# A fused attention and mixture-of-experts kernel: a new ramp, first head iteration and end of the router, and a later start of GpSimd's split

## The diff under test

Head 0 no longer has its halves moved between partitions by queues: ScalarE's queue loads them a second time from memory, already exchanged, and ScalarE makes the high parts of head 0 and head 1. The low parts of head 1 go to GpSimd, and VectorE's constants are made before the centroids. Iteration 0 gets an order of its own. GpSimd's split of head m also waits until the cap of head m-3 has been evicted. The last two heads' logits are made differently: VectorE multiplies head 14's rows with the turned router weights (`wxt`) during iteration 15, and TensorE multiplies the unnormalised output of head 15 with the weights directly (`wa`), and VectorE normalises the six times eight results; the rows of head 15 are finished by ScalarE beside the routing. The matmul of the gates is put ahead of the turn of the first block. The counts of several `keep_busy` calls are changed. In the diff a head's number is `m`, `n`, `h` or `i`.

```diff
 
         def group_of(i):
 
-            return i // 2 - 1 if i >= 2 and i % 2 == 0 else None
+            return i // 2 - 1 if 2 <= i < NH and i % 2 == 0 else None
 
         def max_place(n, j):
 
             if n == 0:
                 return (ps_w[0], ps_s, ps_o)[j % 3]
+            if n == 1:
+                return ps_w[j % 2]
             if group_of(n - 1) is not None:
                 return ps_w[(0, 0, 0, 1, 1, 0)[j]]
             return ps_w[(0, 0, 0, 1, 0, 1)[j]]
 
...
                 sp.dma_start(q1[b][0:D, :].bitcast(F32), k1[b][D:2 * D, :].bitcast(F32)).then_inc(moved[b], 16)
 
             load_kq(0)
+            sp.wait_ge(cen_loaded, 32)
             load_kq(1)
-            move(0)
             move(1)
             load_kq(2)
             for h in range(3):
                 load_v(h)
             sp.dma_start(wg[:], moe_w_gate.rearrange("(c p) e -> p c e", p=P)).then_inc(wg_loaded, 16)
+            sp.dma_start(wx[:].rearrange("p a d e -> p (a d e)"),
+                         moe_w_gate[DM - 2 * D:DM, :].rearrange("d e -> (d e)").unsqueeze(0).to_broadcast([P, 2 * D * E])
+                         ).then_inc(wx_loaded, 16)
+            sp.wait_ge(wa_set, 2)
+            sp.dma_start(wa[0:D, 0:E], moe_w_gate[DM - D:DM, :]).then_inc(wa_loaded, 16)
             chunk_from = 6
 
             def store_x(gr):
                 pool.wait_ge(kq_loaded[m % 2], 16 * (m // 2 + 1))
                 if m >= QB:
                     pool.wait_ge(s_done, T * (m - QB + 1))
+                    pool.wait_ge(cap_in, m - 2)
                 nc.gpsimd.tensor_tensor(k1[b][:], zkq[m % 2][:], zero, ALU.add).then_inc(hi_done, 1)
                 pool.wait_ge(hi_done, m - 1)
                 nc.gpsimd.tensor_tensor(k0[b][0:D, :], zkq[m % 2][0:D, :], k1[b][0:D, :].bitcast(F32), ALU.subtract)
...
                                allow_small_or_imprecise_dtypes=True)
                 nc.gpsimd.iota(tok_no[:], [[S, B], [1, T]], base=0, channel_multiplier=T,
                                allow_small_or_imprecise_dtypes=True)
+                pool.wait_ge(wx_loaded, 16)
+                nc.gpsimd.tensor_copy(wxt[:].rearrange("p a e d -> p a d e"), wx[:])
                 nc.gpsimd.memset(carry[:], 1.0)
                 nc.gpsimd.affine_select(out=below[:], in_=ones[:], compare_op=ALU.is_gt, fill=0.0,
                                         base=0, pattern=[[1, P]], channel_multiplier=-1).then_inc(pool_chain, 1)
...
                 nc.gpsimd.memset(carry[:, :, 0:1], 0.0).then_inc(router_consts, 1)
 
             pool.wait_ge(nat_m, 1)
+            pool.wait_ge(hi_first, 1)
+            nc.gpsimd.tensor_tensor(k0[1][0:D, :], zkq[1][0:D, :], k1[1][0:D, :].bitcast(F32), ALU.subtract)
+            nc.gpsimd.tensor_tensor(q0[1][D:2 * D, :], zkq[1][D:2 * D, :], k1[1][D:2 * D, :].bitcast(F32),
+                                    ALU.subtract).then_inc(lo_first, 1)
+            pool.wait_ge(lo_first, 2)
             for m in range(2, NH + 2):
+                if m == 3:
+                    pool.wait_ge(nat_m, 2)
                 if m == 5:
                     router_tables()
                 if m < NH:
                     split(m)
+                if m == 2:
+                    pool.wait_ge(nat_m, 2)
                 if m >= 2:
                     v_total(m - 2)
                 if 0 <= m - 7 < CHUNKS:
                                         w_hi[par][:, c, :].bitcast(F32), ALU.subtract).then_inc(w_ready, 1)
 
             low_chunk(1, 1, 0)
-            pool.wait_ge(x_ready, NH)
-            low_chunk(1, 1, 1)
             pool.wait_ge(tok_ready, 1)
             pool.wait_ge(x_stored, 16 * NH // 2)
             k, seen = 0, 1
 
             fetch(4)
             for q in range(1, E + 1):
-                for c in range(2 if q == 1 else 0, CHUNKS):
+                for c in range(1 if q == 1 else 0, CHUNKS):
                     low_chunk(q, q % 2, c)
                     if q == 1:
                         fetch(1)
         def _(act):
             act.dma_start(cen[:, 0, :], centroids.rearrange("h c d -> (h c) d")).then_inc(cen_loaded, 16)
             act.dma_start(cen[:, 1, :], centroids.rearrange("h c d -> (h c) d")).then_inc(cen_loaded, 16)
+            act.dma_start(stage[0:D, STAGES - 1, 0:S], qk[0][D:2 * D, :]).then_inc(zero_loaded, 16)
+            act.dma_start(stage[D:2 * D, STAGES - 1, 0:S], qk[0][0:D, :]).then_inc(zero_loaded, 16)
             act.wait_ge(cen_sq, 1)
             nc.scalar.activation(cst[:, 1:2], cst[:, 0:1], ACT.Sqrt).then_inc(cen_root, 1)
             nc.scalar.preload_act_table_set("natural_log_exp_and_others")
+            act.wait_ge(kq_loaded[0], 16)
+            nc.scalar.copy(k1[0][:], zkq[0][:]).then_inc(zero_hi, 1)
+            act.wait_ge(zero_loaded, 32)
+            nc.scalar.copy(q0[0][0:D, :], stage[0:D, STAGES - 1, 0:S]).then_inc(zero_hi, 1)
+            nc.scalar.copy(k0[0][D:2 * D, :], stage[D:2 * D, STAGES - 1, 0:S]).then_inc(zero_hi, 1)
+            nc.scalar.copy(q1[0][0:D, :], stage[0:D, STAGES - 1, 0:S]).then_inc(zero_hi, 1)
+            act.wait_ge(kq_loaded[1], 16)
+            nc.scalar.copy(k1[1][:], zkq[1][:]).then_inc(hi_first, 1)
 
             def q_mask(n):
 
...
                 act.wait_ge(pv_done, T * (h + 1))
                 if h >= 1:
                     act.wait_ge(out_full, h)
+                if h == NH - 1:
+                    nc.scalar.copy(o_sb[:, 0:HALF], ps_o[0:D + 1, 0, 0:HALF]).then_inc(o_saved, 1)
+                    nc.scalar.copy(o_sb[:, HALF:S], ps_o[0:D + 1, 1, 0:HALF]).then_inc(half_saved, 1)
+                    return
                 nc.scalar.copy(o_sb[:].rearrange("p (a c) -> p a c", a=2),
                                ps_o[0:D + 1, :, 0:HALF]).then_inc(o_saved, 1)
 
                         second_expert(0)
                     save_o(i - 1)
                 if i == 0:
-                    exps(i, range(2))
+                    act.wait_ge(cap_full, 1)
+                    nc.scalar.copy(q1[0][D:D + C, :].rearrange("p (a c) -> p a c", a=2),
+                                   ps_w[0][0:C, :, 0:HALF]).then_inc(cap_in, 1)
+                    exps(i, range(1))
                     q_mask(i + 1)
-                    exps(i, range(2, T // 2))
+                    exps(i, range(1, T // 2))
                 elif 0 <= i < NH:
                     exps(i, range(T // 2))
                 if i + 2 < NH:
                         load_w(expert(1), c, 1)
 
             second_expert(1)
-            x_turned_in(NH // 2 - 1)
+
+            act.wait_ge(lg_shift, B)
+            nc.scalar.activation(lg_exp[:], lg_exp[:], ACT.Exp).then_inc(lg_exped, 1)
+            act.wait_ge(norm_chain, 4 * NH)
+            act.wait_ge(out_taken, NH)
+            for t in range(T):
+                ins = nc.scalar.mul(x[:, (B - 1) * T + t, DM - D:DM], fix[:, t, :], rden[:, t:t + 1])
+            ins.then_inc(x_ready, 1)
 
             act.wait_ge(x_ready, NH)
 
...
 
+            nc.vector.memset(wa[:], 0.0).then_inc(wa_set, 1)
+            dve.wait_ge(wa_set, 1)
...
                                     ALU.subtract).then_inc(cen_ready, 1)
-            dve.wait_ge(consts, 1)
-            for i in range(2):
-                nc.vector.tensor_scalar(natm[i][:], ident[:, 0:3 * C].unsqueeze(1).to_broadcast([P, T, 3 * C]),
-                                        0.0, None, ALU.mult)
-            nc.vector.tensor_copy(ident_r[:], ident[:])
-            nc.vector.tensor_scalar(ident_b[:], ident[:], -BIG, None, ALU.mult).then_inc(cen_ready, 1)
-            for m in range(2):
-                dve.wait_ge(hi_first, m + 1)
-                nc.vector.tensor_tensor(k0[m][0:D, :], zkq[m][0:D, :], k1[m][0:D, :].bitcast(F32), ALU.subtract)
-                nc.vector.tensor_tensor(q0[m][D:2 * D, :], zkq[m][D:2 * D, :], k1[m][D:2 * D, :].bitcast(F32),
-                                        ALU.subtract).then_inc(lo_first, 1)
+            dve.wait_ge(zero_hi, 1)
+            nc.vector.tensor_tensor(q0[0][D:2 * D, :], zkq[0][D:2 * D, :], k1[0][D:2 * D, :].bitcast(F32),
+                                    ALU.subtract).then_inc(zero_lo, 1)
+            nc.vector.tensor_tensor(k0[0][0:D, :], zkq[0][0:D, :], k1[0][0:D, :].bitcast(F32),
+                                    ALU.subtract).then_inc(lo_first, 1)
 
             def mid(a, n):
                 return a.unsqueeze(1).to_broadcast([P, n, a.shape[-1]])
...
                 nc.vector.tensor_tensor(x[:, b * T:(b + 1) * T, hh * D:(hh + 1) * D], fix[:],
                                         last(rden[:], D), ALU.mult).then_inc(x_ready, 1)
 
+            def head_logits():
+
+                mine = lg[:, (B - 1) * T:B * T, :]
+                dve.wait_ge(x_ready, NH - 1)
+                dve.wait_ge(fix_made, 3)
+                for k in range(3):
+                    ts = slice(k * (T // 3), (k + 1) * (T // 3))
+                    if k:
+                        dve.wait_ge(head_lg, 2 * k)
+                    nc.vector.tensor_tensor(
```

(216 more changed lines are left out.)

10 lines of the change are left out of this document (1 added, 9 removed).

## The computation

```python
def _attn_ref(q, k, v, centroids):
    scale = 1.0 / np.sqrt(D)
    q_n = q / (np.linalg.norm(q, axis=-1, keepdims=True) + 1e-06)
    k_n = k / (np.linalg.norm(k, axis=-1, keepdims=True) + 1e-06)
    c_n = centroids / (np.linalg.norm(centroids, axis=-1, keepdims=True) + 1e-06)
    q_assign = np.argmax(np.einsum('bhsd,hcd->bhsc', q_n, c_n), axis=-1)
    k_assign = np.argmax(np.einsum('bhsd,hcd->bhsc', k_n, c_n), axis=-1)
    mask = q_assign[:, :, :, None] == k_assign[:, :, None, :]
    scores = np.where(mask, scale * np.matmul(q, k.transpose(0, 1, 3, 2)), -1000000000.0)
    scores = scores - np.max(scores, axis=-1, keepdims=True)
    attn = np.exp(scores)
    attn = attn / (np.sum(attn, axis=-1, keepdims=True) + 1e-09)
    return np.matmul(attn, v)

def _moe_ref(x, w_gate, w1, w2):        # x is 1536 x 512, 8 experts, hidden size 1024
    logits = x @ w_gate
    expert_idx = np.argmax(logits, axis=1)
    probs = np.exp(logits - logits.max(-1, keepdims=True))
    probs /= probs.sum(-1, keepdims=True) + 1e-09
    gate_w = probs[np.arange(N), expert_idx]
    for e in range(E):
        mask = expert_idx == e
        out[mask] = gate_w[mask, None] * (np.maximum(x[mask] @ w1[e], 0.0) @ w2[e])
    return out

def _moe2_ref(x, w_in, w_out):          # hidden size 2048
    h = x @ w_in
    sp = np.where(h > 20.0, h, np.log1p(np.exp(np.minimum(h, 20.0))))
    return (h * np.tanh(sp)) @ w_out
```

## Baseline

| what | value |
|---|---|
| median of 3 runs | 845.7 us (843.53 to 848.88) |
| time of the profiled execution, and its span | 847.29 us, 845.5 us |
| PE busy, PEld busy | 807.7 us (96%), 661.3 us (78%) |
| DVE, ACT, POOL busy | 571.4 us (68%), 334.3 us (40%), 400.6 us (47%) |
| mean granted TensorE clock | 0.985 |
| DMA | 84.61 MB, mean 100 GB/s |

### One profiled run, no edit

The page is one execution under the profiler, slowest core; times in us unless marked ns, Lnnn a source line. Parts: engine busy times, 40 slices in busy tenths (PEclk is TensorE's granted clock), DMA queues, the critical chain, the costliest instruction groups (busy, mean ns, idle before and its releaser), DMA issues. The chain is left out here.

```text
span 845.5 us, 12262 instructions
## 1 busy us (share of the span) xinstructions
PE 807.7 (96%) x4223; PEld 661.3 (78%) x4224; DVE 571.4 (68%) x1051; ACT 334.3 (40%) x499; POOL 400.6 (47%) x297
## 2 busy tenths in 40 slices
PE   5999999999999999999799999988999999999995
PEld 5777777777767767788688888877998998998994
DVE  4676667777786635454345445569888888888984
ACT  1133444343333333112344333064554555554552
POOL 1433466555560003967999788174223322422323
PEclk9999999999999999899899999999999999999999
DMA  6322344332321022767688676370000000100100
GB/s 162 95 56 75 89 125 142 88 100 81 103 63 37 18 101 71 224 219 247 199 256 263 210 243 210 111 251 0 2 1 13 26 1 1 38 1 1 38 2 37
DMA packets 51424, 84.61 MB, mean 100 GB/s; under 512 B 17008, under 2 KB 23152, under 8 KB 51376
## 3 DMA queue, kind: packets, MB, share of 16 engines
q1 hardware_dynamic: 33200, 37.26, 15.1%
q10 hardware_dynamic: 15696, 38.61, 14.5%
q0 software_dynamic: 2480, 8.13, 3.0%
HBM read 59.59 MB, written 10.49 MB: 83 GB/s over the span
## 5 line engine op out<-in xcount | busy, mean ns | idle before, releaser
L583 POOL TENSOR_TENSOR w_lo<-stage,w_hi 128x1024 fp32r<-128x1024 f32 x72 | 171.0, 2417 | 70.5 <-ACT w_hi L749 32.4
L638 POOL TENSOR_TENSOR g_lo<-t_g,g_hi 128x384 fp32r<-128x384 f32 x64 | 69.2, 1081 | 185.8 <-ACT g_hi L789 185.8
L1223 PE MATMUL ps_o<-probs,v 128*65 128x384 f32 x384 | 140.7, 489 | 0.0
L749 ACT CAST w_hi<-stage 128x1024 fp32r<-128x1024 f32 x70 | 72.7, 1048 | 158.0 <-POOL w_lo L583 81.4
L690 ACT ACTIVATE probs<-ps_s 128x768 f32<-128x768 f32 x96 | 77.9, 811 | 129.5 <-PE ps_s L1212 129.5
L899 DVE TENSOR_REDUCE row_max<-ps_w 128x1 f32<-128x768 f32 x92 | 86.6, 954 | 47.6 <-PE ps_w L1270 47.2
L1506 PE MATMUL ps_in<-x_hi,w_hi 128*128 128x384 f32 x256 | 86.8, 339 | 2.7 <-DVE x_lo L1122 2.7
L1506 PE MATMUL ps_in<-x_lo,w_hi 128*128 128x384 f32 x256 | 86.7, 339 | 0.0
L1506 PE MATMUL ps_in<-x_hi,w_lo 128*128 128x384 f32 x256 | 86.7, 339 | 0.0
L1523 PE MATMUL ps_acc<-w_hi,g_hi 128*128 128x512 f32 x192 | 77.4, 403 | 6.0 <-ACT g_hi L789 3.1
L1223 PEld LDWEIGHTS ps_o<-probs,v 128*65 128x65 f32 x384 | 50.3, 137 | 38.9 <-issue 36.0
(11 more groups left out here) (216 smaller groups left out, 1721.9 us busy)
## 6 DMA issues: line engine op xcount, KB each, us to landing
stage<-in_moe_w_dram ACTq DMA_DIRECT2D x56, 512.0 KB, 4.3
zkq<-in_kq_dram SPq DMA_DIRECT2D x16, 384.0 KB, 3.3
q<-k SPq DMA_DIRECT2D x32, 192.0 KB, 3.3
x_in<-xb SPq DMA_DIRECT2D x17, 256.0 KB, 4.4
y_rows<-y_sb SPq DMA_DIRECT2D x16, 256.5 KB, 4.2
stage<-in_moe_w_dram SPq DMA_DIRECT2D x8, 512.0 KB, 4.6
stage<-in_moe_w_in_dram ACTq DMA_DIRECT2D x8, 512.0 KB, 4.5
stage<-in_moe_w_out_dram ACTq DMA_DIRECT2D x8, 512.0 KB, 4.3
```

The source lines that it names most:

```text
L583: nc.gpsimd.tensor_tensor(w_lo[par][:, c, :], stage[:, c % STAGES, :], w_hi[par][:, c, :].bitcast(F32), ALU.subtract).then_inc(w_ready, 1)
L638: nc.gpsimd.tensor_tensor(g_lo[s % 2][:], t_g[:], g_hi[s % 2][:].bitcast(F32), ALU.subtract).then_inc(g_ready, 1)
L749: nc.scalar.copy(w_hi[par][:, c, :], stage[:, c % STAGES, :]).then_inc(w_hi_done, 1)
L1223: ins = nc.tensor.matmul(ps_o[0:D + 1, a, 0:HALF], v1[h % 3][:, j, 0:D + 1], probs[j % 2][:, a * HALF:(a + 1) * HALF], start=(j == 0), sto ...
```

## On the chip

Run time stayed within half a per cent, down by 0.39%.

| | before | after |
|---|---|---|
| median | 845.7 us (843.32 to 848.88, 13 runs) | 842.88 us (840.47 to 844.64, 13 runs) |
| ratio after to before | | 0.9961, 95% interval 0.9945 to 0.9978 |
| profiled execution, its span | 847.29 us, 845.5 us | 841.51 us, 839.8 us |

What follows compares the result with a forecast made beforehand. A chain across engines was taken to bound the ramp and router's end, with TensorE nearly full between; 3.5 + 2.5 + 1.5 + 3 - 0.5 + 4 - 0.5 + 1.5 = 15 us gave 831 us, range 825 to 838 us.

Steps and rivals of the forecast that it cites:

- start to cap 1: Ramp and iteration 0: 3.5 us from earlier similarities, 2.5 us from an undisturbed cap, 1.5 us from a new order.
- heads, waits around the cap removed: Heads: where GpSimd's split overlaps cap and masks, TensorE waits, 0.49 and 1.42 us before iteration 12's turns; 3 us gained.
- heads, what the later split meets: Heads: GpSimd's later split meets other VectorE work of the head, which mostly has slack; 0.5 us lost.
- cap 15 to tokens: Router: shorter path from last head's save to last logits gains 4 us, less 0.5 us for the rows' sum.
- gates ahead of the first block's turn: Router's end: the gate matmul ahead of the block's turn brings the first expert matmul (343.83 us) forward by another 1.5 us.
- The forecast's own way to end slower: Later split stops VectorE's masks and normalisation in 12 heads, 1.3 us each, and the last rows' late store delays the gather: 850 us.
- the earlier similarities of head 0: Ramp: with exchanged halves loaded directly they start at about 10 us, not 13.28 us, held by ScalarE's copies; 3.5 us gained.
- the undisturbed cap: Head 0: VectorE operations of 1.10 and 1.84 us beside GpSimd's split take about 0.2 us with it later; 2.5 us gained.
- the new order of iteration 0: Iteration 0: a new order with fewer filling transposes, estimated to gain 1.5 us.
- Everything behind 344 us should only shift: Everything behind 344 us, after the router: expected only to shift in time, with no term of its own in the sum.

## Review

### Why the prediction was wrong

The forecast was 15 us less. The change brought 3.3 us by the ratio (0.9961, interval 0.9945 to 0.9978), 2.8 us between the medians and 5.7 us between the two profiled executions. In the profiles, with "cap n" the start of VectorE's eviction of head n's turned row maxima and "tokens" the write of `slot_tok` that lets the gathers go:

| part | forecast, us | measured, us |
|---|---|---|
| start to cap 1 | -7.5 | -8.84; -5.24 against another execution of the same code as before |
| heads, waits around the cap removed | -3 | -2.44, cap 11 to cap 13 |
| heads, what the later split meets | +0.5 | +6.22, cap 4 to cap 11 |
| cap 15 to tokens | -3.5 | -3.44 |
| gates ahead of the first block's turn | -1.5 | first expert matmul 7.69 us earlier, the tokens 8.57 us |
| experts and dense stage | 0 | +1.89 and +0.98 |

**The main cause.** The later start of GpSimd's split moves everything that GpSimd does in a head, and in heads 4 to 11 its last part, the two operations on the first expert's weights, then runs while VectorE wants `sim_eq`. There `sim_eq` took 2.08 us in place of 0.35 us, the row maximum behind it came late, and TensorE waited 6.6 us for it in 8 waits. The stretch from cap 4 to cap 11 took 133.63 us against 127.41 us. The wait put alone into the kernel before gave 133.58 us and a time ratio of 1.0038. With the split late as in the change and only the weight operations held back until `sim_id` was made, the stretch took 126.71 us, the kernel 834.85 us, and the ratio was 0.9872. So 7 to 8 us of the missing gain hang on this one meeting (6.9 us in the stretch, 8.0 us between the medians), and without it the time lies inside the forecast range of 825 to 838 us.

**The step that failed** was "the later split will in turn meet other VectorE work of the head, which mostly has slack; I take off 0.5 us". The term measured 6.2 us and not 0.5 us. It priced the split and left out what GpSimd does behind it. The forecast's own way to end slower was a stop of VectorE on the path in each of 12 heads, 1.3 us each; it was 8 heads, TensorE waiting 0.8 us in each, by the weight operations and not by the split. The rows for it were in the trace of before: in the iteration of head 5 GpSimd's `w_lo` ended at 132.3 us and `sim_eq` began at 133.14 us, a gap of 0.8 us, and the move, counted from the cap, was 2.7 us. The slack that the forecast relied on was real, but for another operation: before, the weight operations met VectorE's `x` and stretched it from 0.56 to as much as 2.30 us, and TensorE had no wait for it there. The move carried the same kind of meeting from `x` to `sim_eq`, which had no slack.

**The rule behind it.** `sim_eq` was issued at 125.06 us, while GpSimd's `w_lo` ran from 124.56 to 126.93 us, and ended at 127.14 us, just behind it. The Trainium skill states this on its page "SBUF — State Buffer", section "Who interferes with whom": "A DVE instruction with two SBUF inputs contends with a GpSimd instruction that reads SBUF", and the one that is issued first keeps the other out for its whole length. By that rule, the trace agrees: `sim_eq` has two inputs there and waited out `w_lo`. The same section says that a tensor_reduce doesn't contend on this chip; the reduction to `sim_mx` took 0.35 us at 123.24 us, inside GpSimd's `w_hi` (122.58 to 124.47 us), and agrees.

**The other heads.** Forecast: 3 us less, by the removal of the waits around the cap. Measured: 2.44 us less from cap 11 to cap 13, right in kind and nearly in size. All of it lies at the start of iteration 12: behind head 0 it was the only head before the change in which `nat_v` was stretched (1.56 us for 0.26 us). The eighth of the stretched `sim_eq` lies in this stretch too; with the weight operations held back the gain there was 2.87 us.

**The ramp and the first iteration.** Forecast: 3.5 us for the earlier similarities of head 0, 2.5 us for the undisturbed cap, 1.5 us for the new order of iteration 0, 7.5 us in all. Measured: 3.8 us (13.28 to 9.49 us), 2.5 us (`row_cap` and `nat_v` 0.43 us for 2.94 us), and 8.84 us in all to cap 1. That the sum came out is in part luck. The profiled execution of before was a slow one there: the same code in another execution reached cap 1 3.6 us sooner, with 24 transposes in 2.84 us in place of 4.28 us. Against that one the gain is 5.2 us: 2.8 us up to the eviction of the cap of head 0 (25.17 against 27.95 us), where 6 us were forecast, and 2.5 us in iteration 0, where 1.5 us were. The similarities started 3.3 us sooner than there, but 1.7 us of it were lost again before `row_cap` (13.83 us after them, where it was 12.15 us); TensorE waited 0.76 us for the low parts of head 1, which the change gives to GpSimd, and its granted clock was 0.50 (1.2 GHz) from 11 to 14 us, behind waits of 0.81 and 0.17 us, where both executions of the code before show 1.00. How the loss divides between these isn't shown. Three more executions of the changed ramp began the similarities at 8.6 to 8.8 us and yet evicted the cap of head 0 only at 25.6 to 25.8 us. That the slow ramp is also why the two profiles differ by more than the medians fits the numbers, but wasn't tested.

One term was hidden: without the later split the new first iteration would have lost. With the wait of the split taken out of the changed kernel it reached cap 1 at 46.49 us, not at 42.07 to 42.77 us, since at the cap of head 1 `row_cap` and `nat_v` took 1.31 and 1.85 us and TensorE stood for 2.36 and 1.43 us. The forecast gave the later split the credit for the undisturbed cap of head 0; that cap was as free without it (0.17 and 0.26 us), since another new line holds the split of head 3 back.

**The router.** Forecast: 3.5 us up to the tokens. Measured: 3.44 us, and the step from the save of the last head to the last logits fell from 6.8 to 2.9 us, 3.9 us for the 4 us forecast. The forecast of another 1.5 us from the gates ahead of the first block's turn failed: the first expert matmul came 8.93 us behind the tokens where it had been 8.05 us, and the first block's output 21.79 us where it had been 22.12 us. In three variants of the changed kernel (without the wait of the split, with the weight operations held back, with one chunk on VectorE) the output came 24.44, 19.96 and 22.52 us behind the tokens, so one profile doesn't decide a gain of this size. The first gather starts 1.25 us behind the tokens where it was 0.47 us, released by the landing of the store of the last rows, and not by the tokens as before. That store is issued at 322.41 us, 4.8 us ahead of the tokens; before it was issued 12.2 us ahead of them (323.56 us). This half of the forecast's slower way did happen, at a price of 0.8 us for the first gather.

**"Everything behind 344 us should only shift"** failed too: from the tokens to the last expert block's output 1.89 us more passed, and from there to the end 0.98 us more. In this profile TensorE had a new wait of 1.85 us for `w_lo`, since it had come 8.9 us forward and GpSimd's low parts only 6.15 us (366.39 against 372.54 us). The chunk that the change moved behind the first gathers doesn't explain it: with that chunk given to VectorE the stretch took 219.44 us against 219.35 us, and GpSimd waited for the gathers to land. Nor is the new wait the whole of it: the changed kernel without the wait of the split had only the one wait that the kernel before has too (4.76 us, before 4.52 us), and the stretch still took 218.99 us against 217.46 us. The gathers didn't land later either by their medians (4.0 us from issue to landing, before 4.4 us). So the cause of the 1.89 us stays open, and so does that of the 0.98 us of the last stage. All four changed kernels have the latter (292.8 to 293.2 us, before 292.3 us, before with the wait 292.1 us).

### What to carry to other kernels

When a wait is put ahead of one operation of an engine, list everything that the engine does behind it in that iteration, move it all by the same time, and look at what the neighbouring engine does there. Here a VectorE operation of 0.35 us that fell into a GpSimd operation of 2.37 us lasted until that one's end, so the gap of 0.8 us between them was the bound on how far GpSimd's work could be moved. That VectorE's operations "mostly have slack" must be asked of each one: `x` had it, `sim_eq` had not. A forecast for the ramp needs two profiles of before, since here one execution differed from the other by 3.6 us with the same code.

### What the runs showed of the hardware

- A VectorE operation that is held up by GpSimd's doesn't show this as idle time, but as its own length. `sim_eq` took 2.08 us for 0.35 us beside `w_lo`. Without the new wait, `nat_v` of head 1 took 1.85 us for 0.26 us beside the second operation of the split, and `row_cap` 1.31 us for 0.17 us beside the first. `row_cap` has one input of 6 elements per partition.
- The pace of TensorE in the ramp differs from execution to execution: 24 transposes in 4.28 or 2.84 us in the same place of the same code, with a granted clock of 1.00 shown for both.
- Behind the waits of 2.36 us and 1.43 us for the cap of head 1 the granted clock was 0.66 in 45 to 50 us, with 0.50 (1.2 GHz) from 46 to 49 us, and heads 1 to 4 took 54.52 us where they take 52.8 us.
